# Attention products of an attention and two-MLP kernel placed on four parts of the array instead of two

## What was changed

Units 8 to 15 (`hf` 1) get their token rows in the opposite half of the partitions, with the two blocks of 32 tokens swapped within the half, and products of the two halves alternate in one stage. q of these units is held in extra slots of a tile `kz`, over the rows of the other head, where the masked k'q product is stored too, and `su` holds state and u of one head in opposite row halves, so that one product over 128 rows gives state times q plus u times the masked gram product. FT is gone. Each k, v and beta load goes in six parts instead of two, some of the first from ScalarE's queue, and stages stand two dense units apart.

```diff
+        def tok(hf, h):
+            return HALVES[h ^ hf]
+        def first_quad(hf, h):
+            return 2 * (h ^ hf) + hf
+        def token_parts():
+            for h in range(2):
+                yield HALVES[h], units(0), h, slice(0, T)
+                for i in range(2):
+                    yield quad(2 * (1 - h) + 1 - i), units(1), h, slice(SB * i, SB * i + SB)
...
-            stages = (28, 30, 31, 32, 33, 34, last_o, last_o + 2, last_o + 4, last_o + 6, last_o + 8, last_o + 10)
             for n, st in enumerate(chain(2 * p) + chain(2 * p + 1)):
-                m = stages[n // 2]
+                m = 30 + 2 * n
...
                 elif kind == "GG":
                     for j in range(UQ):
                         w = UQ * g + j
-                        for h, rows in zip(HALVES, LOW):
-                            mm = pe.matmul(bk[h, 2 * T * j:2 * T * (j + 1)], kq1[rows, w, e, 0],
-                                           kq1[rows, w, e].rearrange("p i t -> p (i t)"), start=True, stop=True)
-                    mm.then_inc(full[g % 2], 1)
+                        for hf in range(2):
+                            for h, rows in enumerate(LOW):
+                                both = kz1[rows, w, e, 0:2 + h:1 + h] if hf else kq1[rows, w, e]
+                                mm = pe.matmul(bk[hf][tok(hf, h), 2 * T * j:2 * T * (j + 1)].rearrange("p (i t) -> p i t", t=T),
+                                               kt(p, hf, w, e, rows), both, start=True, stop=True)
+                            if j == UQ - 1:
+                                mm.then_inc(full[hf], 1)
...
                 elif kind == "H1":
+                    bk = in_banks(*st)
                     for j in range(UH):
-                        w = UH * hf + j
-                        for h, rows in zip(HALVES, LOW):
-                            mm = pe.matmul(bk[h, j * T:j * T + D], kq(p)[rows, w, e, 0], state[rows, c % 2, hf, j, :],
-                                           start=True, stop=True)
-                    mm.then_inc(full[hf], 1)
+                        for hf in range(2):
+                            for h, rows in enumerate(LOW):
+                                s = su[rows, c % 2, h, j, :] if hf else state[rows, c % 2, j, :]
+                                mm = pe.matmul(bk[hf][tok(hf, h), j * T:j * T + D], kt(p, hf, j, e, rows), s,
+                                               start=True, stop=True)
+                            if j == UH - 1:
+                                mm.then_inc(full[hf], 1)
...
                 elif kind == "HY":
-                    for j in range(UH):
-                        w = UH * hf + j
-                        for h, rows in zip(HALVES, LOW):
-                            o = bk[rows, j * T:(j + 1) * T]
-                            if c:
-                                pe.matmul(o, state[rows, c % 2, hf, j, :], kq(p)[rows, w, e, 1], start=True, stop=False)
-                            mm = pe.matmul(o, u_sb[h, hf, j, :], pt(c)[h, w, :], start=c == 0, stop=True)
+                    for j in range(0, UH, 2):
+                        if c:
+                            for i in (j, j + 1):
+                                for h, rows in enumerate(LOW):
+                                    pe.matmul(to(0, i, h), state[rows, c % 2, i, :], kq(p)[rows, i, e, 1], start=True, stop=False)
+                        for i in (j, j + 1):
+                            for h in range(2):
+                                pe.matmul(to(0, i, h), u_sb[tok(0, h), i, :], pt(c)[tok(0, h), i, :], start=c == 0, stop=True)
+                    for j in range(UH):
+                        for h in range(2):
+                            mm = pe.matmul(to(1, j, h), su[:, c % 2, h, j, :], kz(p)[:, j, e, 1 + h, :], start=True, stop=True)
```

More of the change, by code:

```diff
@@ L80, in build @@
         with ExitStack() as first:
-            kq0 = sb("kq0", [P, U, 2, 2, T], F32, first)
-            gp0 = [sb(f"gp0_{i}", [P, U, 2, T], F32, first) for i in range(2)]
+            kq0 = sb("kq0", [P, UH, 2, 2, T], F32, first)
+            kz0 = sb("kz0", [P, UH, 2, 3, T], F32, first)
+            gs0 = [sb(f"gs0_{i}", [P, U, T], F32, first) for i in range(2)]
+            pt0 = [sb(f"pt0_{i}", [P, UH, T], F32, first) for i in range(2)]
         m_hi = sb("m_hi", [P, KC, TILE], F32R)
@@ L100, in build @@
         kinv = sb("kinv", [P, SB])
-        gp1 = [sb(f"gp1_{i}", [P, U, 2, T]) for i in range(2)]
+        gs1 = [sb(f"gs1_{i}", [P, U, T]) for i in range(2)]
+        pt1 = [sb(f"pt1_{i}", [P, UH, T]) for i in range(2)]
         dgc = sb("dgc", [P, SB, SB])
@@ L142, in kq, with kz, kt @@
             return kq1 if p else kq0
+        def kz(p):
+            return kz1 if p else kz0
+        def kt(p, hf, j, e, rows):
+            return (kz if hf else kq)(p)[rows, j, e, 0]
         def gs(c):
-            return (gp1 if c >= 2 else gp0)[c % 2][:, :, 0]
+            return (gs1 if c >= 2 else gs0)[c % 2]
         def pt(c):
-            return (gp1 if c >= 2 else gp0)[c % 2][:, :, 1]
+            return (pt1 if c >= 2 else pt0)[c % 2]
         def unit_view(x, h2_, c):
@@ L175, in build @@
         NSOL = ROWS + 2
-        def both(kind, c):
-            return [(kind, c, 0), (kind, c, 1)]
         def chain(c):
-            return [st for kind in ("H1", "H2", "H3", "H4", "HS", "HY") for st in both(kind, c)]
+            return [(kind, c) for kind in ("H1", "H2", "H3", "H4", "HS", "HY")]
         def norms(p):
@@ L239, in beside @@
             if p > 1:
[L240 to L244, removed]
+                for n, g in enumerate(TR_ORDER):
+                    at[(0, 1, 3, 5)[n // 2]].append(("TR", p, g))
+                for g in range(2):
+                    at[2 + 4 * g].append(("GG", 2 * p, g))
+                    at[4 + 4 * g].append(("GG", 2 * p + 1, g))
                 for j in range(2):
-                    at[6 + j].append(("DG", 2 * p, j))
-                    at[8 + j].append(("DG", 2 * p + 1, j))
-            s = 10 if p > 1 else 1
+                    at[8 + j].append(("DG", 2 * p, j))
+                    at[10 + j].append(("DG", 2 * p + 1, j))
+            s = 12 if p > 1 else 1
             at[s].append(("IN", p))
@@ L295, in build, with is_full, is_free @@
         for st in seq:
[L296 to L299, removed]
+            if st[0] in ("GG", "H1", "H2", "H3", "H4", "HS") or st[0] == "HY" and st[1] >= 2:
+                banks = (0, 1)
+            elif st[0] in ("TR", "TRK", "TRQ"):
+                banks = (st[-1] % 2,)
             elif st[0] == "B":
-                b = 0
+                banks = (0,)
             else:
                 continue
[L304 to L313, removed]
+            for b in banks:
+                nth[st, b] = used[b]
+                used[b] += 1
+        def is_full(b, *st):
+            return full[b], nth[st, b] + 1
+        def is_free(b, *st):
+            return free[b], nth[st, b] + 1
         def g_slot(i, j):
@@ L339, in x_rows, with load_k @@
                 queue.dma_start(x_raw[row:row + n, kc].rearrange("p (b s) -> p b s", b=B)[:, :, lo:hi],
-                                yv[T * (h % 2) + e:T * (h % 2) + e + n, :, h // 2, lo:hi]).then_inc(loaded, 16)
+                                yv[T * y_half(h) + e:T * y_half(h) + e + n, :, h // 2, lo:hi]).then_inc(loaded, 16)
+        def load_k(queue, p, j):
+            for rows, w, h, t in token_parts():
+                queue.dma_start(k_raw[p % 2][rows, j, w], unit_view(k, h, 2 * p + j)[t, w]).then_inc(k_ld[p % 2], 16)
+        NT = len(list(token_parts()))
         block = ctx.enter_context(nc.Block())
@@ L363, in _ @@
                         for hf in range(2):
-                            sp.wait_ge(*is_full("HS", 2 * p - 3, hf))
-                    for h in range(2):
-                        sp.dma_start(k_raw[p % 2][HALVES[h], j], unit_view(k, h, 2 * p + j)).then_inc(k_ld[p % 2], 16)
+                            sp.wait_ge(*is_full(hf, "HS", 2 * p - 3))
+                    load_k(sp, p, j)
                 elif kind == "LV":
@@ L372, in _ @@
                         for hf in range(2):
[L373 to L379, removed]
+                            sp.wait_ge(*is_free(hf, "H1", c - 2))
+                    for rows, w, h, t in token_parts():
+                        sp.dma_start(v_raw[rows, c % 2, w], unit_view(v, h, c)[t, w]).then_inc(v_ld[c % 2], 16)
                 elif kind == "WL":
@@ L410, in _ @@
                     else:
-                        for hf in range(2):
-                            sp.wait_ge(*is_free("HY", 2 * p + 1, hf))
+                        for b in range(2):
+                            sp.wait_ge(*is_free(b, "HY", 2 * p + 1))
                         sp.wait_ge(unit_ok, NU * (p - 1) + last_ab + 1)
@@ L445, in in_bank, with in_banks @@
                 return att[b]
+            def in_banks(*st):
+                return [in_bank(b, *st) for b in range(2)]
             for st in seq:
```

(180 more changed lines are left out.)

231 lines of the change are left out of this document (99 added, 132 removed).

## What the kernel has to compute

```python
def _attn_ref(q, k, v, beta):                 # (4, 8, 768, 48); beta (4, 8, 768)
    k_n = k / (np.linalg.norm(k, axis=-1, keepdims=True) + 1e-06)
    for t in range(S):
        y[:, :, t] = np.einsum('bhd,bhde->bhe', q[:, :, t], state)
        v_old = np.einsum('bhde,bhd->bhe', state, kt)
        state = state + bt[:, :, :, None] * np.einsum('bhd,bhe->bhde', kt, vt - v_old)
x = (x @ w_a) * (x @ w_b) @ w_out             # width 1536
h = x @ w_in                                  # width 2048
g = np.maximum(h, 0.0) + alpha * np.minimum(h, 0.0)
out = g @ w_out2
```

## Where the time went without the edit

| | |
|---|---|
| median time | 1108.39 us |
| profiled execution, its span | 1109.61 us, 1107.9 us |
| PE busy, share of span | 1091.4 us, 99% |
| PEld, DVE, ACT, POOL | 84%, 49%, 36%, 9% |
| instructions on PE | 10483 matmuls |
| granted TensorE clock | 0.998 |
| chain that ended last | PE 97%, ACT 1%, DVE 1%, DMA 1% |
| DMA | 203.84 MB, mean 184 GB/s |

### One profiled run, no edit

The page is one execution under the profiler, slowest core; times in us unless marked ns, Lnnn a source line. Parts: engine busy times, 40 slices in busy tenths (PEclk is TensorE's granted clock), DMA queues, the critical chain, the costliest instruction groups (busy, mean ns, idle before and its releaser), DMA issues.

```text
span 1107.9 us, 24565 instructions
## 1 busy us (share of the span) xinstructions
PE 1091.4 (99%) x10483; PEld 930.2 (84%) x10483; DVE 544.4 (49%) x837; ACT 395.4 (36%) x722; POOL 104.7 (9%) x95
## 2 busy tenths in 40 slices
PE   7899999999999999999999999999999999999998
PEld 5678888998888898888899888899888889988898
DVE  5868834443773343584433386434368432322333
ACT  3334335553213344321344321334431233411343
POOL 1125642350000010000010000001000000000000
PEclk9999999999999999999999999999999999999999
DMA  9637986695974466694466496437546346666562
GB/s 153 131 80 256 288 299 200 205 355 157 239 207 119 131 215 191 166 249 127 144 180 194 140 256 186 131 122 221 186 144 196 103 130 188 209 203 195 185 190 87
DMA packets 194044, 203.84 MB, mean 184 GB/s; under 512 B 111952, under 2 KB 141664, under 8 KB 193936
## 3 DMA queue, kind: packets, MB, share of 16 engines
q1 hardware_dynamic: 193312, 202.01, 62.6%
q10 hardware_dynamic: 496, 0.11, 0.1%
q0 software_dynamic: 128, 0.14, 0.0%
HBM read 166.04 MB, written 31.46 MB: 178 GB/s over the span
## 4 chain that ended last, share of the span: by engine, by line
PE 97%; ACT 1%; DVE 1%; DMA 1%; SPq 1%; issue 0%; DVEq 0%
PE bank L430 27%; PE bank L432 25%; PE bank L431 25%; PE bank L499 3%; PE bank L532 2%; PE bank L591 2%; PE bank L590 2%; PE bank L553 2%; PE bank L550 2%; PE bank L566 2%; PE bank L456 1%; PE bank L556 1%; PE bank L506 1%; PE bank L478 1%; DMA k_raw<-in_k_dram 0%
## 5 line engine op out<-in xcount | busy, mean ns | idle before, releaser
L775 ACT CAST g_hi<-g_sb 128x512 fp32r<-128x512 f32 x168 | 104.1, 620 | 261.0 <-DVE g_sb L992 171.6
L430 PE MATMUL bank<-x_hi,w_two 128*128 128x512 f32 x432 | 172.5, 399 | 1.7 <-DVE x_lo L981 1.7
L997 DVE SCALAR_TENSOR_TENSOR g_sb<-f_sb,neg_alpha,e_sb 128x512 f32<-128x512 f32 x96 | 72.7, 758 | 204.1 <-ACT f_sb L772 202.1
L431 PE MATMUL bank<-x_lo,w_two 128*128 128x512 f32 x432 | 168.6, 390 | 0.0
L432 PE MATMUL bank<-x_hi,w_two 128*128 128x512 f32 x432 | 168.5, 390 | 0.0
L1003 DVE TENSOR_TENSOR g_lo<-g_sb,g_hi 128x512 fp32r<-128x512 f32 x168 | 120.7, 718 | 81.9 <-ACT g_hi L775 81.6
L432 PE MATMUL bank<-w_two,g_lo 128*128 128x384 f32 x384 | 129.5, 337 | 0.0
L430 PE MATMUL bank<-w_two,g_hi 128*128 128x384 f32 x384 | 129.4, 337 | 0.0
L431 PE MATMUL bank<-w_two,g_hi 128*128 128x384 f32 x384 | 128.9, 336 | 0.0
L992 DVE TENSOR_TENSOR g_sb<-e_sb,bank 128x512 f32<-128x512 f32 x72 | 49.5, 687 | 145.2 <-PE bank L432 144.8
L430 PE MATMUL bank<-m_hi,w_two 128*128 128x512 f32 x288 | 115.7, 402 | 0.1
(11 more groups left out here) (117 smaller groups left out, 1604.6 us busy)
## 6 DMA issues: line engine op xcount, KB each, us to landing
w_two<-split_scratch SPq DMA_DIRECT2D x340, 384.0 KB, 3.5
split_scratch<-w_two SPq DMA_DIRECT2D x68, 384.0 KB, 4.2
w_ring<-in_moe_w_out_dram SPq DMA_DIRECT2D x28, 192.0 KB, 4.0
k_raw<-in_k_dram SPq DMA_DIRECT2D x24, 192.0 KB, 4.8
k_tok<-in_k_dram SPq DMA_DIRECT2D x24, 192.0 KB, 5.0
q_tok<-in_q_dram SPq DMA_DIRECT2D x24, 192.0 KB, 5.3
v_raw<-in_v_dram SPq DMA_DIRECT2D x24, 192.0 KB, 4.3
out_dram<-o_sb SPq DMA_DIRECT2D x24, 192.0 KB, 3.4
```

Of the source, the lines that this page charges most:

```text
L430: pe.matmul(dst, lhs_hi, rhs_hi, start=start, stop=False)
L431: pe.matmul(dst, lhs_hi, rhs_lo, start=False, stop=False)
L775: act.copy(g_hi[:, j % GR], g_sb[:, j % GR]).then_inc(gh_ok, 1)
L997: dve.scalar_tensor_tensor(g_sb[:, j % GR], f_sb[:, f % 2], neg_alpha[:, f:f + 1], e_sb[:, f % 2], ALU.mult, ALU.add).then_inc(g_ok, 1)
```

## Forecast, written ahead of the run

TensorE, busy almost without a gap once the first tile is under way, was taken as the bound: 1108.4 us before, less 68 for attention products, plus 3 for the start, gives 1043 us, range 1031 to 1057.

## Measured

The edit saved 4.0% of the run time.

The changed kernel takes 1063.38 us (median of 4 runs, 1062.53 to 1064.98) against 1108.47 us of the kernel before in the same session: ratio 0.9595, 95% interval 0.9578 to 0.9612, 45 us less. The forecast was 1043 us, 1031 to 1057; the time lies above it.

What follows compares the result with a forecast made beforehand.

Steps and rivals of the forecast that it cites:

- the pace in four parts: Attention products: small groups' 15 and 11 ns a product, against 28 and 21 in two parts, should hold for longer groups.
- HY, the output stage: HY per chunk: from 3.6 us to 1.9 us if stacked products in two column parts overlap, 2.6 us if not.
- 68 us behind the first tile: Inserted attention groups between dense units: 0.48 x 141 us gained, less up to 8 if stacked products run one by one.
- two dense units between stages (4.2 us) hide the evictions: Outside the start: evictions cost nothing because 4.2 us of dense work lies between attention stages.
- at the start little is won ... I add 3 us: Start: solver-bound until 52 us, then evictions following products, more and narrower copies and three times the token loads; 3 us added.
- the serial stages: Start, behind the solver: both halves finish together, so evictions follow the products instead of running beside them; within the 3 us.
- the solver sets when they begin: Start: the solver, not TensorE's queue, sets the time until 52 us, when the serial stages follow.

## Afterwards

### Why the forecast had the direction and not the size

**Main cause of the measured outcome: four parts of the array at once.** The change took the kernel from 1108.47 to 1063.38 us. With nothing changed back but the order of the products, so that neighbours lie in two parts and never in four, the kernel takes 1110.09 us, the time of before (ratio 1.0005, 0.9994 to 1.0016). The attention groups between the dense matmuls of the MLPs took 166.9 us before, 106.9 after and 148.9 with that order. 42 of the 60 us won there are thus the overlap in four parts, 18 are the rest, 10 of them in HY, which has 96 products instead of 128. Those 18 us were still won with the order undone; a first dense matmul 16.1 us later than before (82.4 to 98.5) took them back, so that 1110 us is the time of before by chance. Alternating the two halves without moving them in the array won nothing (167.3 us, kernel at 1116.0 us).

**Right: the pace in four parts.** The forecast read it from 32-product groups of an identity that stood in the kernel before, 15 and 11 ns a product against 28 and 21, and held it for longer groups. Measured between starts: H1 14.8 ns a product, H2 to H4 10.8 ns and 0.91 us a group instead of 1.55 to 1.57. The Trainium skill, page TensorEngine Tiling (Array Packing), Key Properties, says that tiles operate independently, so that different ones can run at the same time; the trace agrees, 14.8 against 29.4 ns.

**Right: HY, the output stage.** Forecast 3.6 to 1.9 us a chunk, if column halves overlap; measured 3.86 to 2.18, the same difference of 1.7. The stacked products (128 rows, state and u at once) run at 28.5 ns, forecast about 28, and at 51 ns when neighbours share the column half; with that order HY took 2.89 us, ten times 0.71 us more, and the kernel, in its only run, 1071.75 us.

**Mis-sized: the forecast won 68 us behind the first tile, the kernel 59 to 60.** The forecast had "two dense units between stages (4.2 us) hide the evictions", and that does not hold everywhere: 5.6 us of the miss are new waits, four times 0.93 us in which GG waits for ScalarE's six narrower copies behind the transposes, four times 0.47 us in which H2 waits for the solver. Moving the stages by one unit took H2's wait (1.9 us) away and 3.9 us in all off the kernel (1059.44 us); GG's stayed and moved to another group. The remaining 2 to 3 us are that a GG group loses 0.85 us and not 0.93, 1.3 us over 16 groups, and rounding.

**The step that failed: "at the start little is won ... I add 3 us".** It was 14.4 us. The forecast counted the serial stages, and those it had nearly right: 22.9 to 25.3 us, 2.4 more. It took for granted that the solver sets when they begin, and does so at the old time. Neither held. First, the solver (VectorE's inversion of the diagonal blocks) itself starts 5.7 us later, at 26.7 us: the first gram products begin at 15.3 and not 12.7 us, because beta, whose load is now issued behind those of k on ScalarE's queue, lands only at 12.3 us, and its transposes stand in TensorE's queue in front of the gram products; and then these run at a granted clock of 0.50 (3.61 us for 64, not 2.08). Second, H2, the first serial stage, is released by TensorE's own queue and not by the solver. Before, that cost 1.6 us (solver done at 50.4 us, H2 at 51.97); now it costs 8.5 us (56.0 and 64.44). The transposes of the next tile begin 4.1 us later and take 2.7 us longer, because ScalarE has more and narrower copies behind them. Its GG groups take 5.3 us longer: in the start each group fills both banks, so ScalarE's five copies (three waits of 1.85 us) come between groups instead of beside them, and the clock, which falls to 0.50 at 43 us, takes back what the faster products won. So TensorE leaves GG at 55.6 instead of 43.5 us with 30 fillers (warm-up matmuls) still to run, 8.9 us, more than half of that time at the low clock. Without 24 of them H2 started 6.6 us earlier and the kernel took 1059.08 us, 4.3 less; the serial stages did not get longer for it. So the fillers' place in the queue is shown as a cause of the loss, for 4 of the 11 us that are missing in the start. The later solver and the longer transposes and GG are read from one trace each, and no run took them out one by one; how much of them is queue and how much clock stays open.

Sum: 65 us forecast, 45 measured; of the 20 missing, 11 lie in the start and 9 behind it.

### What to carry to other kernels

Small products ran at twice the pace when four neighbours in the queue lay in four different parts of the array instead of two (14.8 against 29.4 ns), and most of it was lost when only their order was changed (26.4 ns): alternate them in the innermost loop, and price the pace from any small group in the trace that already does it. Merging two halves into one stage takes away the eviction that ran beside the products; where the stages are serial the engine then waits (merging alone made the kernel before 7 us longer). Recount the fillers whenever the work in front of them gets later: what was filler becomes path. Before trusting that the other engine sets the end, add up the queue of the engine that has to answer it.

### What the runs showed of the hardware

- Start to start of small fp32 products, at a clock of 1.00: 29.4 ns in two parts and 14.8 in four (H1, 48 columns), 21.4 and 10.8 ns for the 32-row products of H2 to H4, 60 and 27 ns for GG's 128 columns; 128-row products of 64 columns 51 ns in one column half at a time and 28.5 ns with two halves in turn. The Trainium skill, page TensorE: Matmul & The Clock Gate, section "Wait — 56ns, not 53.3ns?", has starts never closer than about 25 ns; products in different parts came at 14.8 and 10.8 ns here, and for them the measurement decides: this floor does not hold across parts.
- Row parts that write the same bank in different partitions ran at once: in the two-part order the H1 products of a half all write one bank and still come 26.4 ns apart for 48 columns (1.66 us from the first to the last start of 64), where the 51 ns that 64 columns take in one column half make about 38 ns for 48, an estimate from that row.
- The granted clock fell to 0.50 (1.2 GHz) four times in the start of the changed kernel (at 12.4, 29.5, 43.1 and 73.8 us) and once in that of the kernel before (22.0 to 25.4 us). The longest time, 43 to 60 us, came behind 3 us in which TensorE was busy for 1.36.
